# Recurrence of an RWKV-style layer: three row tiles of 128 for each batch in place of four of 96

## The edit

Each batch now has three row tiles of 128 instead of four of 96. Row tile n holds pair n in the same rows as before, and in the 16 rows that were padding (48 to 63 and 112 to 127) a third of the fourth pair's 48 rows for each of its two heads. Scans, products and range checks run on 12 row tiles in place of 16. For the fourth pair (p % 4 == 3) the parts of kG, rPW and Wx are copied together from the three row tiles by transfers between SBUF tiles into kG_last, rPW_last and Wx_last, and its betas are summed from the three tiles' columns. The transfers and their waits stand in SyncE's order among the loads. Matmuls that read kG and rPW take 48 rows instead of 64. The host lays out r, k, w and u in this form, with w already padded, so each load is one transfer of 128 rows, and the memsets of the load buffers are gone. Other memsets move from VectorE to GpSimd.

```diff
+def row_tile(p):
+
+    return PT * (p // HP) + p % HP if p % HP < PT else None
+
+
+def tiles_till(p):
+
+    return PT * (p // HP) + min(p % HP, PT)
+
+
+def pair_of(n):
+
+    return HP * (n // PT) + n % PT
...
+        def load_rows(e, dst, src, landed, n, part=slice(0, P)):
+            e.dma_start(dst[n % 2][part, :], src[n, part, :]).then_inc(landed[n % 2], 16)
+
+        def landed_by(n):
+
+            return 16 * (n // 2 + 1)
+
+        def moved_by(n):
+
+            return 32 * (n // 2 + 1)
+
+        def batch_moved(e, moved, c):
+
+            for n in (PT * c + PT - 1, PT * c + PT - 2):
+                e.wait_ge(moved[n % 2], moved_by(n))
...
+            def move(dst, src, n, moved):
+
+                for h in range(2):
+                    o = HB * h + SP16 * (n % PT)
+                    sp.dma_start(dst[o:o + SP16, :], src[HB * h + D:HB * (h + 1), :]).then_inc(moved[n % 2], 16)
+
+            def move_kG(n):
+
+                if n < NR:
+                    sp.wait_ge(kG_r, n + 1)
+                    follow(sp, A_full, 2 * HP * (n // PT))
+                    move(kG_last, kG[n % 2], n, kG_moved)
+
+            def move_rPW(n):
+
+                if n < NR:
+                    sp.wait_ge(rPW_r, n + 1)
+                    follow(sp, Y_full, HP * (n // PT))
+                    move(rPW_last, rPW[n % 2], n, rPW_moved)
+
+            def move_Wx(n):
+
+                if n < NR:
+                    sp.wait_ge(Wx_r, n + 1)
+                    follow(sp, S_ready, HP * (n // PT))
+                    move(Wx_last.rearrange("p e q -> p (e q)"), Wx[n % 2].rearrange("p e q -> p (e q)"), n, Wx_moved)
+
+            load_rows(sp, wz, w_rows, w_in_s, 0)
+            load_rows(sp, klin, k_rows, k_in_s, 0)
+            load_rows(sp, wz, w_rows, w_in_s, 1)
             load_v(0)
-            sp.wait_ge(cleared, 1)
-            with nc.allow_non_contiguous_dma("small constants"):
-                for h in range(2):
-                    sp.dma_start(usel[h * HB:h * HB + D, :, h], u.rearrange("(p h) d -> d p h", h=2)[:, :, h]).then_inc(u_in, 16)
+            sp.dma_start(usel[:], u_rows).then_inc(u_in, 16)
+            load_rows(sp, klin, k_rows, k_in_s, 1)
+            load_v(1)
             sp.wait_ge(zeroed, 3)
-            load_k(1)
-            load_v(1)
+            move_Wx(0)
             move_kG(0)
             next_w(2)
...
+            move_rPW(0)
             next_k(2)
             next_r(2)
...
+                n = PT * (p // HP)
+                if p % HP == 0:
+                    if p > 0:
+                        move_rPW(n)
+                        next_w(n + 2)
+                    move_Wx(n + 1)
+                    move_kG(n + 1)
+                    move_rPW(n + 1)
+                    next_w(n + 3)
+                    if p > 0:
+                        next_k(n + 2)
+                        next_r(n + 2)
+                elif p % HP == 1:
+                    move_Wx(n + 2)
+                    move_kG(n + 2)
+                    move_rPW(n + 2)
+                    next_w(n + 4)
+                    next_k(n + 3)
+                    next_r(n + 3)
+                elif p % HP == 2:
+                    next_k(n + 4)
+                    next_r(n + 4)
+                else:
+                    move_kG(n + 3)
+                    move_Wx(n + 3)
                 next_v(p + 2)
-                next_w(p + 4)
-                next_k(p + 3)
-                next_r(p + 3)
...
+                n = row_tile(p)
+                keys, queries = (kG_last, rPW_last) if n is None else (kG[n % 2], rPW[n % 2])
+                if t == 0 and n is None:
+                    batch_moved(pe, kG_moved, p // HP)
+                    batch_moved(pe, rPW_moved, p // HP)
+                elif t == 0:
+                    pe.wait_ge(kG_r, n + 1)
+                    pe.wait_ge(rPW_r, n + 1)
...
             def betas(p):
 
-                pe.wait_ge(kr_r, p + 1)
+                n = row_tile(p)
+                if n is None:
+                    return
+                pe.wait_ge(kr_r, n + 1)
                 pe.wait_ge(back_copied[1], p + 1)
-                follow(pe, beta_s, p)
+                follow(pe, beta_s, n)
                 if p == 0:
-                    pe.wait_ge(u_in, 32)
+                    pe.wait_ge(u_in, 16)
                 for q in range(Q):
                     for half in range(2):
                         rows = slice(half * HB, (half + 1) * HB)
-                        mm = pe.matmul(ps[rows, T1, BETA + 2 * q:BETA + 2 * q + D], kr[:, q * C + half * HB:q * C + (half + 1) * HB],
+                        mm = pe.matmul(ps[rows, T1, BETA + 4 * q:BETA + 4 * q + D], kr[:, q * C + half * HB:q * C + (half + 1) * HB],
                                   usel[:, p % HP, :], start=True, stop=True, skip_group_check=True)
                 mm.then_inc(betas_full, 1)
...
             def check_range(n):
 
-                if n >= NP:
+                if n >= NR:
                     return
-                act.wait_ge(w_in_s[n % 2], 32 * (n // 2 + 1))
+                act.wait_ge(w_in_s[n % 2], landed_by(n))
...
             def chunk_products(n):
-                if n >= NP:
+                if n >= NR:
                     return
                 act.wait_ge(scanned, 2 * n + 1)
-                follow(act, S_ready, n - 1)
+                if n >= 2:
+                    act.wait_ge(S_ready, pair_of(n - 2) + 1)
+                    act.wait_ge(Wx_moved[n % 2], moved_by(n - 2))
                 nc.scalar.activation(Wx[n % 2][:, :, 0:Q - 1], Gz[:].rearrange("d (q s) -> d q s", s=W1)[:, 1:Q, 0].unsqueeze(1).to_broadcast(
                     [P, D, Q - 1]), ACT.Copy).then_inc(Wx_r, 1)
...
+                if n is not None:
+                    act.wait_ge(betas_full, n + 1)
                 follow(act, Y_full, p)
-                cp(beta[:], ps[0:C, T1, BETA:BETA + 2 * Q], beta_s)
-                act.wait_ge(beta_s, p + 1)
+                if n is not None:
+                    cp(beta[:, p % HP].rearrange("t q m -> t (q m)"), ps[0:C, T1, BETA:BETA + 4 * Q], beta_s)
+                    act.wait_ge(beta_s, n + 1)
+                else:
+                    act.wait_ge(beta_sum, 2 * (p // HP + 1))
...
+            act.wait_ge(tidied, 4)
             chunk_products(0)
             check_range(1)
             keep_back(0)
             chunk_products(1)
             check_range(2)
             for p in range(NP):
+                n = PT * (p // HP)
                 step(p, 0)
                 bonus(p)
-                chunk_products(p + 2)
+                if p % HP == 0:
+                    chunk_products(n + 2)
+                elif p % HP == 2:
+                    chunk_products(n + 3)
+                elif p % HP == 3:
+                    chunk_products(n + 4)
                 step(p, 1)
-                check_range(p + 3)
+                if p % HP >= 1:
+                    check_range(n + 2 + p % HP)
                 step(p, 2)
                 if p + 1 < NP:
                     keep_back(p + 1)
...
             def decayed_k(n):
-                if n >= NP:
+                if n >= NR:
                     return
-                v_.wait_ge(k_in_s[n % 2], 32 * (n // 2 + 1))
+                v_.wait_ge(k_in_s[n % 2], landed_by(n))
+                if n >= 2:
+                    v_.wait_ge(kG_moved[n % 2], moved_by(n - 2))
                 vec.tensor_tensor(c3(kG[n % 2][:]), c3(klin[n % 2][:]), w3(Gz[:])[:, :, 1:W1], ALU.mult).then_inc(kG_r, 1)
 
             def decayed_r(n):
-                if n >= NP:
+                if n >= NR:
                     return
-                v_.wait_ge(r_in_s[n % 2], 32 * (n // 2 + 1))
+                v_.wait_ge(r_in_s[n % 2], landed_by(n))
+                if n >= 2:
+                    v_.wait_ge(rPW_moved[n % 2], moved_by(n - 2))
...
+            def sum_betas(c):
+
+                v_.wait_ge(beta_s, PT * (c + 1))
+                follow(v_, bv_done, 2 * Q * HP * c)
+                vec.tensor_tensor(beta_last[:], beta[:, 0, :, 2:4], beta[:, 1, :, 2:4], ALU.add).then_inc(beta_sum, 1)
+                v_.wait_ge(beta_sum, 2 * c + 1)
+                vec.tensor_tensor(beta_last[:], beta_last[:], beta[:, 2, :, 2:4], ALU.add).then_inc(beta_sum, 1)
...
+                j = p % HP
                 if p == 2:
                     v_.wait_ge(tidied, TIDIED)
                     v_.wait_ge(consts, 16 * (3 + H))
                 if p > 0:
                     mask(0, p)
-                decayed_k(p + 1)
+                if j < 2:
+                    decayed_k(n + 1 + j)
+                if j == 3:
+                    sum_betas(p // HP)
                 step(p, 0)
-                suffix_scan(p + 2)
+                if j == 0:
+                    suffix_scan(n + 2)
+                elif j == 1:
+                    prefix_scan(n + 2)
+                elif j == 2:
+                    suffix_scan(n + 3)
+                else:
+                    suffix_scan(n + 4)
```

(160 more changed lines are left out.)

53 lines of the change are left out of this document (19 added, 34 removed).

## The computation

```python
# B, H, S, D = 4, 8, 768, 48; w in 0.8 .. 0.95
for t in range(S):
    cur = np.einsum('bhd,bhe->bhde', u[None] * kt, vt)
    y[:, :, t] = np.einsum('bhd,bhde->bhe', rt, state + cur)
    state = wt[:, :, :, None] * state + np.einsum('bhd,bhe->bhde', kt, vt)
x = y.transpose(0, 2, 1, 3).reshape(B * S, H * D)     # 3072 x 384
x = moe(x)          # 8 experts, top 2, relu, 384 -> 1024 -> 384
h = x @ w_in;  out = (h - np.tanh(h)) @ w_out         # 384 -> 2048 -> 384
```

## The kernel as it stood

| what | value |
| --- | --- |
| time, median of 3 | 1109.97 us |
| profiled execution's span | 1108.7 us |
| TensorE (PE) busy | 1060.5 us, 96% |
| VectorE (DVE) busy | 698.6 us, 63% |
| ScalarE (ACT) busy | 586.8 us, 53% |
| GpSimd (POOL) busy | 154.6 us, 14% |
| PE busy, 0 to 25 / 25 to 55 / 55 to 95 us | 9.28 / 26.70 / 35.55 us |
| PE busy, 95 to 135 / 135 to 175 / 175 to 215 us | 33.84 / 33.15 / 36.33 us |
| PE busy, 215 to 255 us | 40.00 us |

### Its profile

How to read it: one execution, slowest core, us unless ns; L and a number is a source line. 1 busy time by engine, 2 the same in 40 slices (tenths; PEclk the granted TensorE clock), 3 DMA queues, 4 the chain that set the end, 5 groups by cost and what they waited for, 6 DMA issues and landing times.

```text
span 1108.7 us, 22772 instructions
## 1 busy us (share of the span) xinstructions
PE 1060.5 (96%) x8159; PEld 949.3 (86%) x8159; DVE 698.6 (63%) x905; ACT 586.8 (53%) x921; POOL 154.6 (14%) x211
## 2 busy tenths in 40 slices
PE   4897978999999999999999999899999999999998
PEld 3786767999999999999999999688888888888887
DVE  8998886699677777777777777433343423434332
ACT  5776756564576666667766777322323233232322
POOL 2110704268200000000000001401102020020000
PEclk9999989999999999999999999999999999999999
DMA  7654537698798889888888886400202020020000
GB/s 133 156 133 111 174 87 240 219 313 312 243 301 284 290 284 294 293 286 287 289 294 287 291 285 223 122 1 17 70 1 85 0 72 13 0 85 0 29 1 28
DMA packets 119920, 183.87 MB, mean 166 GB/s; under 512 B 12080, under 2 KB 80944, under 8 KB 119856
## 3 DMA queue, kind: packets, MB, share of 16 engines
q1 hardware_dynamic: 105248, 152.44, 43.9%
q0 software_dynamic: 6144, 18.88, 5.2%
q10 hardware_dynamic: 8464, 11.70, 3.0%
HBM read 155.67 MB, written 27.33 MB: 165 GB/s over the span
## 4 chain that ended last, share of the span: by engine, by line
PE 80%; DVE 12%; issue 3%; DMA 2%; SPq 1%; ACT 1%; POOL 1%; DVEq 0%; ACTq 0%; POOLq 0%
PE ps L866 6%; PE ps L868 6%; PE ps L867 6%; PE ps L886 6%; PE ps L884 6%; PE ps L794 6%; PE ps L885 6%; PE ps L790 6%; PE ps L791 6%; PE ps L741 4%; PE ps L750 4%; PE ps L742 4%; DVE w_lo L1577 2%; PE ps L767 2%; PE ps L766 2%
## 5 line engine op out<-in xcount | busy, mean ns | idle before, releaser
L1577 DVE TENSOR_TENSOR w_lo<-w_raw,w_hi 128x1536 fp32r<-128x1536 f32 x140 | 243.3, 1755 | 62.5 <-ACT w_hi L940 62.4
L940 ACT ACTIVATE w_hi<-w_raw 128x1536 fp32r<-128x1536 f32 x140 | 204.8, 1483 | 45.1 <-PE ps L794 45.1
L1577 DVE TENSOR_TENSOR gg<-ps,th 128x1024 f32<-128x1024 f32 x48 | 58.8, 1225 | 171.1 <-ACT th L1193 171.1
L790 PE MATMUL ps<-w_hi,h_hi 128*128 128x384 f32 x440 | 151.7, 345 | 0.1
L794 PE MATMUL ps<-w_hi,h_lo 128*128 128x384 f32 x440 | 148.6, 338 | 0.1
L791 PE MATMUL ps<-w_lo,h_hi 128*128 128x384 f32 x440 | 147.0, 334 | 0.0
L1930 POOL DMA_INDIRECT yy<-yg,slot_g x48 | 49.0, 1020 | 646.5 <-DVE w_lo L1577 401.3
L1193 ACT ACTIVATE th<-ps 128x1024 f32<-128x1024 f32 x48 | 49.3, 1028 | 164.4 <-PE ps L868 164.4
L741 PE MATMUL ps<-xT_hi,w_hi 128*128 128x256 f32 x480 | 119.7, 285 | 1.4 <-ACT xT_hi L940 1.4
L742 PE MATMUL ps<-xT_lo,w_hi 128*128 128x256 f32 x480 | 119.4, 284 | 0.0
L866 PE MATMUL ps<-x2T_hi,win_hi 128*128 128x512 f32 x288 | 112.7, 391 | 1.3 <-DVE x2T_lo L1577 1.3
(11 more groups left out here) (268 smaller groups left out, 1927.9 us busy)
## 6 DMA issues: line engine op xcount, KB each, us to landing
w_raw<-in_moe_w SPq DMA_DIRECT2D x140, 768.0 KB, 6.0
xt_in<-xg SPq DMA_DIRECT2D x20, 384.0 KB, 5.9
yg<-y_out ACTq DMA_DIRECT2D x20, 384.0 KB, 6.2
klin<-in_k_cols SPq DMA_DIRECT2D x32, 144.0 KB
v_nat<-in_v_pairs SPq DMA_DIRECT2D x16, 288.0 KB, 3.4
wz<-in_w_cols SPq DMA_DIRECT2D x30, 144.0 KB, 3.8
rlin<-in_r_cols SPq DMA_DIRECT2D x28, 144.0 KB, 4.0
out<-o_out SPq DMA_DIRECT2D x5, 768.0 KB, 4.0
```

Of the source, the lines that this page charges most:

```text
L790: pe.matmul(o, h_hi[:, f, cols], w2_hi[:, f, :], start=(f == 0), stop=False, skip_group_check=True)
L940: nc.scalar.activation(dst, src, ACT.Copy).then_inc(s, 1)
L1577: vec.tensor_tensor(dst, a, b, ALU.subtract).then_inc(s, 1)
```

## Measured

Change in run time: +1.6%.

The changed kernel is slower: 1130.05 us at the median of 7 executions against 1110.88 us for the kernel before, measured again beside it. The ratio of the two is 1.0155, with a 95% interval of 1.0108 to 1.0202, or about 17 us. One disturbed execution of 1521.3 us is left out of the ratio; the other six lie between 1122.3 and 1138.0 us. The profiled execution spans 1128.5 us.

The account below looks back on a forecast made before the run. VectorE and TensorE were taken to share the limit in the recurrence. About 17 us gained against about 15 lost at three boundaries and 1 to 3 in clock nearly cancel: 1109 us, range 1096 to 1119.

Parts of the forecast that it names:

- thinner work of VectorE: In the recurrence, four of sixteen row tiles removed free 25 us of VectorE, of which about 17 us surface as gain.
- three stalls at the batch boundaries: At each later batch's first pair, the late w load idles TensorE 6 to 7 us; three cost about 15, partly hiding routing.
- only clock term: After the boundary stalls in the recurrence, some clock is lost, 1 to 3 us.
- both readers of the load: At batch boundaries ScalarE wants w one pair earlier for a range check, and VectorE before its second mask.
- largest term: In about six routing-bound steps of the recurrence, 1.5 us gained in each, 9 us.
- At the start: At the kernel's start the first load no longer waits for memsets, gaining 2 to 3 us.
- bad case: At the three boundaries the stall costs its full 7 us each time and the clock falls after each: 1118 us.

Follow-up runs that it names:

- the reordered one: Changed kernel with all w, k and r loads ahead of the copies in SyncE's order: 1113.1 us with 48 rows, 1099.01 us with 64.

## Afterwards

### Why the prediction was wrong

The prediction was 1109 us, within 1096 to 1119, with gain and cost nearly cancelling: about 17 us gained by the thinner work of VectorE, about 15 us lost in three stalls at the batch boundaries, and 1 to 3 us of clock. The kernel took 1130.05 us, a ratio of 1.0155, or 17 us more than before.

**The main cause is two losses, each of about 1%.** One is clock lost by matmuls that read 48 rows in place of 64, the other is loads issued too late. In the changed kernel with the matmuls of scores and inter put back to 64 rows, everything else kept, the time was 1116.3 us, ratio 1.0029; so the 48 rows cost 1.26%, 14 us. With the loads also issued ahead of the copies it was 1099.0 us, ratio 0.9904; so the late loads cost 1.25%, 14 us. What is left is the gain of the row tiles, 0.96%, 11 us. (In both runs the rows put back belong to the fourth pair, so the scores were wrong; the stretch after the recurrence kept its length within 3 us.) The sum, 14 + 14 - 11, is 17 us by the way these steps are taken. Taken in the other order the loads count for 1.8% and the rows for 0.7%; the intervals leave open whether that difference is real.

**The step that failed is one that the prediction didn't take.** Its sum has no term for the change from 64 to 48 rows, and its only clock term, 1 to 3 us, is for the stalls. By the length of a matmul nothing was missing: 12 score matmuls take 0.87 us at 2.4 GHz with 64 rows or with 48. But with that cut alone the kernel before took 1119.9 us in place of 1111.4, a ratio of 1.0106 (1.0073 to 1.0139; the medians alone would give 0.8%), and its granted clock stood at 0.50 from 100 to 120 us, where an execution of the kernel before had 0.83. The rows left out were zeros, so nothing was saved, and what was paid was clock. Means over the executions show it each time: 0.984 with 64 rows and 0.973 with 48 in the kernel before, 0.978 and 0.968 in the changed kernel, 0.986 and 0.975 in the reordered one. A clock lower by 0.011 makes 1.1% of the time, or 12 us, as an estimate from these means. The Trainium skill, in "TensorE: Matmul & The Clock Gate", section "What's actually happening", ties the clock to how busy the engine has been recently. The busy time of the profile doesn't foretell the loss: from 20 to 200 us TensorE was busy for 154.4 us before, at a clock of 0.92, and for 158.9 us with 48 rows, at 0.87. The measured times decide.

With the numbers measured the sum comes right: 11 us gained in place of 17, 14 us lost to the stalls with their clock in place of 16 to 18, and 14 us lost to the rows in place of nothing.

**The stalls were where they were forecast, and in sum of that size.** It was foreseen that the load of w would stand behind the copy that waits for Y_full, land about 5.5 us after it, and leave TensorE idle for 6 to 7 us. At the first boundary the load landed 5.0 us after it and the betas came 6.81 us late; the other two stalls were shorter, and at all three together TensorE stood idle for 15.0 us before the betas. Putting the loads first, at 64 rows, brought 14 us back, the clock after the stalls included, where the prediction had about 15 and 1 to 3 for the clock. It had also named both readers of the load. Moving ScalarE's check one pair later, with nothing else changed, left the time at 1129.3 us, since VectorE's scan of the same w then held the second mask: the wait before the output matmuls rose from 10.2 to 19.8 us. Not foreseen was that k came late too, for 5.8 us of VectorE's waiting.

**The gain was put too high**, at 17 us, and measured as 11, in a kernel with late loads and 48 rows both taken away. The largest term, 1.5 us in each of six steps bound by routing, 9 us in all, came only in part. TensorE's waits for a mask fell by 4.4 us: ahead of the output matmuls from 14.8 to 13.8 us, ahead of the scores from 5.5 to 2.1. Freeing 25 us of VectorE's time did little for the one instruction that TensorE waits for. At the start, where 2 to 3 us were forecast, the first score matmul began 1.0 us earlier (11.1 us in place of 12.1).

**The bad case lacked the rows too.** From 20 to 206 us the mean granted clock was 0.80, against 0.94 from 20 to 186 us before. The prediction's bad case, 1118 us, was a full stall three times with clock, and the changed kernel at 64 rows came close to it, with 1116.3 us. That the bytes of the copies matter is not shown: with 8 columns copied in place of 768 the kernel took 1125.6 us, ratio 1.0105, and the intervals overlap.

### What to carry to other kernels

When a transfer with a late wait joins an in-order queue, list what stands behind it and who needs that soonest; loads whose buffers are free go ahead of it, and all readers of a late load have to be counted, since relieving one of them only moves the stall (1129.3 us in place of 1130.1). Before trimming the rows of matmuls to the ones that carry data, measure it where the rest are zeros anyway: here the trimmed rows shortened no matmul, and cost 1.1% of the whole kernel through the clock. A version with the loads first, the check later and 64 rows in the inter part, where the state tile's padding is zero, took 1105.7 us, 0.7% under the kernel before, computes what the reference asks, and is the one to keep.

### What the hardware showed that was not expected

The number of rows of small fp32 matmuls moved the granted clock, with the same instructions in the same order: 1111.4 us and a mean clock of 0.984 at 64 rows, 1119.9 us and 0.973 at 48, a ratio of 1.0106, and 1.0056 with 48 rows in the scores alone. What in the chip connects the two was not tried. Nor did a busy engine always get its clock back soon: with 48 rows and early loads, one execution stood at 1.2 GHz from about 90 to 130 us with TensorE busy for 39.2 of the 40 us. The scatter between executions grows with it, 1102.8 to 1124.6 us there, against 1097.0 to 1104.7 us for the same kernel with 64 rows.
